# A fused attention and two-layer MLP kernel: the MLP's token tile changed from four chunks of 384 to three of 512

**Profiler page.** One profiled execution on the slowest core, in us unless ns is written; L12 is line 12 of the kernel. 1 busy time (PEld: TensorE's weight loads), 2 busy tenths in 40 slices (PEclk: granted clock), 3 DMA queues, 4 the chain that ended last, 5 costly groups with the idle time before them and its releaser, 6 DMA issues.

```text
span 816.6 us, 14970 instructions
## 1 busy us (share of the span) xinstructions
PE 776.9 (95%) x4368; PEld 730.6 (89%) x4368; DVE 732.6 (90%) x843; ACT 614.6 (75%) x1257; POOL 616.1 (75%) x575
## 2 busy tenths in 40 slices
PE   4899999999999999999999999998999999999997
PEld 4799999999988988999999999987888999999995
DVE  3688889888886999999799889999999999998996
ACT  2688888888886677766667676787878778777774
POOL 2556686677624999998699879989987777776774
PEclk8899999999999999999999999999999999999999
DMA  7637556565620232000000002222101001001001
GB/s 197 160 83 182 144 123 170 138 147 128 135 60 1 78 104 78 2 1 1 0 0 0 0 1 78 78 78 78 53 1 40 1 1 39 0 0 39 0 0 39
DMA packets 35753, 50.13 MB, mean 61 GB/s; under 512 B 3840, under 2 KB 20480, under 8 KB 35712
## 3 DMA queue, kind: packets, MB, share of 16 engines
q1 hardware_dynamic: 35712, 49.63, 23.5%
HBM read 26.42 MB, written 3.15 MB: 36 GB/s over the span
## 4 chain that ended last, share of the span: by engine, by line
PE 35%; POOL 16%; DVE 11%; issue 3%; ACT 2%; POOLq 0%; DVEq 0%; ACTq 0%
DVE t_d L895 7%; PE bank L540 6%; PE bank L541 6%; PE bank L539 6%; POOL t_u L1017 4%; POOL t_g L1020 4%; POOL g_lo L1037 3%; PE bank L566 3%; PE bank L568 3%; PE bank L567 3%; PE bank L574 3%; PE bank L575 3%; PE bank L576 3%; POOL w_b L1055 2%; DVE t_g L898 2%
## 5 line engine op out<-in xcount | busy, mean ns | idle before, releaser
L1037 POOL TENSOR_TENSOR g_lo<-t_g,g_hi 128x384 fp32r<-128x384 f32 x128 | 131.9, 1031 | 71.7 <-ACT g_hi L719 71.7
L885 DVE RECIPROCAL t_d<-t_d 128x384 f32<-128x384 f32 x64 | 162.6, 2541 | 8.7 <-ACT t_d L698 8.5
L895 DVE RECIPROCAL t_d<-t_d 128x384 f32<-128x384 f32 x64 | 162.3, 2537 | 1.3 <-POOL t_d L1029 1.3
L800 DVE TENSOR_SCALAR_CACHE_REDUCE prob<-ps_s 128x768 f32<-128x768 f32 x96 | 91.7, 955 | 23.9 <-PE ps_s L440 20.4
L719 ACT ACTIVATE g_hi<-t_g 128x384 fp32r<-128x384 f32 x128 | 66.8, 522 | 55.3 <-DVE t_g L898 52.9
L541 PE MATMUL bank<-x_hi,w_b 128*128 (+1 forms) x320 | 108.0, 337 | 0.0
L540 PE MATMUL bank<-x_lo,w_b 128*128 (+1 forms) x320 | 107.9, 337 | 0.0
L539 PE MATMUL bank<-x_hi,w_b 128*128 (+1 forms) x320 | 107.9, 337 | 0.0
L606 ACT ACTIVATE prob<-prob,nmax 128x768 f32<-128x768 f32 x96 | 90.4, 942 | 12.3 <-DVE prob L800 12.3
L811 DVE TENSOR_TENSOR pt_lo<-ps_t,pt_hi 128x384 fp32r<-128x384 f32 x160 | 81.5, 550 | 12.4 <-ACT pt_hi L624 11.7
L624 ACT ACTIVATE pt_hi<-ps_t 128x384 fp32r<-128x384 f32 x160 | 70.0, 491 | 28.7 <-PE ps_t L455 28.3
(11 more groups left out here) (123 smaller groups left out, 2305.5 us busy)
## 6 DMA issues: line engine op xcount, KB each, us to landing
w_raw<-moe_w_in_dram SPq DMA_DIRECT2D x32, 256.0 KB, 2.7
w_raw<-moe_w_out_dram SPq DMA_DIRECT2D x32, 256.0 KB, 2.7
q_raw<-q_dram SPq DMA_DIRECT2D x8, 384.0 KB, 4.2
k_raw<-k_dram SPq DMA_DIRECT2D x8, 384.0 KB, 4.6
qb<-q_hi SPq DMA_DIRECT2D x16, 192.0 KB
qa<-q_hi SPq DMA_DIRECT2D x16, 192.0 KB
qb<-q_lo SPq DMA_DIRECT2D x16, 192.0 KB
kb<-k_hi SPq DMA_DIRECT2D x16, 192.0 KB
```

What stands on the lines that cost most here:

```text
L800: nc.vector.tensor_scalar(prob[:, t % 3, :].rearrange("p (o k) -> p o k", o=2), ps_s[:, t % 2, :, 0:HALF], MASKED, FAR, ALU.min, ALU.min, ...
L885: nc.vector.reciprocal(t_d[:, j, :], t_d[:, j, :]).then_inc(rc_ok, 1)
L895: nc.vector.reciprocal(t_d[:, j, :], t_d[:, j, :]).then_inc(rc_ok, 1)
L1037: tt(g_lo[:, f % 4, :], t_g[:, f % 2, :], g_hi[:, f % 4, :].bitcast(F32), ALU.subtract).then_inc(gl_ok, 1)
```

**Starting point.**

- median of 3 executions: 818.8 us (818.66 to 820.35)
- profiled execution: time, span: 818.42 us, 816.6 us
- TensorE matmul busy: 776.9 us (95%)
- VectorE busy: 732.6 us (90%)
- ScalarE busy: 614.6 us (75%)
- GpSimd busy: 616.1 us (75%)
- both kinds of reciprocal on VectorE, 64 each: 162.6 and 162.3 us

**Reference program.**

```python
x = attention(q, k, v, mask=q_bucket == k_bucket)      # (2*768, 512)
h = x @ w_in                                           # layer 1
sp = np.where(h > 20.0, h, np.log1p(np.exp(np.minimum(h, 20.0))))
x = (h * np.tanh(sp)) @ w_out
h = x @ w_in2                                          # layer 2
P = a[0] + a[1]*h + a[2]*h**2 + a[3]*h**3
Q = 1.0 + abs(b[0])*abs(h) + abs(b[1])*h**2
out = (P / (Q + 1e-06)) @ w_out2
```

**Change tried.** The chunks become 512 tokens wide, three to a layer; the middle one takes 256 tokens of each batch, as a strided operand. With 512 columns a bank is full, and the first sums rotate through three banks in place of four. The fourth, bank 2, takes the result of the reciprocal, which was written over its SBUF operand before. The buffer t_h is gone: layer 1 copies the hidden tile into t_g, and layer 2 overwrites t_u. The buffer t_d is single. y_f is larger, and the attention's spare buffers lie in it. The loops over the middle chunks are written out.

```diff
-CH = 2 * B
+TOK = 512
+CH = B * S // TOK
+CT = TOK // P
...
-        x_hi = sb("x_hi", [P, CH * KT, HALF], F32R)
-        x_lo = sb("x_lo", [P, CH * KT, HALF], F32R)
+        x_hi = sb("x_hi", [P, PAIRS, S], F32R)
+        x_lo = sb("x_lo", [P, PAIRS, S], F32R)
         w_raw = sb("w_raw", [P, 2, 2, 512], F32)
-        y_f = sb("y_f", [P, KT, HALF], F32)
+        y_f = sb("y_f", [P, KT, TOK], F32)
         w_a = sb("w_a", [P, WRES, 4, 512], F32R)
+        y_a = y_f[:].rearrange("p m t -> p (m t)")[:, 0:4 * HALF].rearrange("p (o k) -> p o k", o=4)
+        pj = y_f[:, KT - 1, 0:2 * P].rearrange("p (n m) -> p n m", n=2)
...
-        t_h = sb("t_h", [P, 2, HALF], F32, mlp)
-        t_e = sb("t_e", [P, 2, HALF], F32, mlp)
-        t_u = sb("t_u", [P, 2, HALF], F32, mlp)
-        t_d = sb("t_d", [P, 2, HALF], F32, mlp)
-        t_g = sb("t_g", [P, 2, HALF], F32, mlp)
-        g_hi = sb("g_hi", [P, 4, HALF], F32R, mlp)
-        g_lo = sb("g_lo", [P, 4, HALF], F32R, mlp)
+        t_e = sb("t_e", [P, 2, TOK], F32, mlp)
+        t_u = sb("t_u", [P, 2, TOK], F32, mlp)
+        t_g = sb("t_g", [P, 2, TOK], F32, mlp)
+        t_d = sb("t_d", [P, TOK], F32, mlp)
+        g_hi = sb("g_hi", [P, 4, TOK], F32R, mlp)
+        g_lo = sb("g_lo", [P, 4, TOK], F32R, mlp)
         w_b = sb("w_b", [P, FT - WRES, 4, 512], F32R, mlp)
         bank = [ps(f"bank{i}", [512], mlp) for i in range(8)]
-        hid = [bank[i] for i in (7, 0, 1, 2)]
         acc = bank[3:7]
+        inverse = bank[2]
...
+        def hid(layer, c, f):
+            return bank[(7, 0, 1)[number(layer, c, f) % 3]]
+
+        def tokens(x, c, k):
+            if c == 1:
+                return x.rearrange("p (b k) s -> p b k s", b=B)[:, :, k, TOK:S]
+            return x[:, k + KT * (c // 2), 0:TOK]
+
+        def like_tokens(y, c):
+            return y.rearrange("p (b t) -> p b t", b=B) if c == 1 else y
...
         def all_steps(eng, step, tail):
-            for f in range(FT):
-                step(0, 0, f, first_splits.get(f))
-            with eng.Fori(1, CH - 1) as c:
+            for c in range(CH):
                 for f in range(FT):
-                    step(0, c, f, None)
-            for f in range(FT):
-                step(0, CH - 1, f, second_splits.get(f))
-            for f in range(FT):
-                step(1, 0, f, second_splits.get(FT + f))
-            with eng.Fori(1, CH) as c:
+                    step(0, c, f, (first_splits.get(f) if opening(c) else
+                                   second_splits.get(f) if c == CH - 1 else None))
+            for c in range(CH):
                 for f in range(FT):
-                    step(1, c, f, None)
+                    step(1, c, f, second_splits.get(FT + f) if opening(c) else None)
             tail()
...
-                if layer == 1 and not (opening(c) and f < 4):
-                    pe.wait_ge(th_ok, n - TILES - 3)
-                elif layer == 1 or not (opening(c) and f < 4):
-                    pe.wait_ge(h_cp, n - 3)
-                z = hid[f % 4][:, 0:HALF]
+                if n >= TILES + 3:
+                    pe.wait_ge(th_ok, n - TILES - 2)
+                elif n >= 3:
+                    pe.wait_ge(h_cp, n - 2)
+                z = hid(layer, c, f)[:, :]
                 for k in range(KT):
                     whi = w_tile(f, 0)[:, k * P:(k + 1) * P]
                     wlo = w_tile(f, 1)[:, k * P:(k + 1) * P]
-                    mm(z, whi, x_hi[:, c * KT + k, :], start=k == 0, stop=False)
-                    mm(z, whi, x_lo[:, c * KT + k, :], start=False, stop=False)
-                    x = mm(z, wlo, x_hi[:, c * KT + k, :], start=False, stop=k == KT - 1)
+                    hi, lo = tokens(x_hi, c, k), tokens(x_lo, c, k)
+                    mm(z, whi, hi, start=k == 0, stop=False)
+                    mm(z, whi, lo, start=False, stop=False)
+                    x = mm(z, wlo, hi, start=False, stop=k == KT - 1)
...
             def copy_hidden(c, f):
                 n, j = number(0, c, f), f % 2
                 act.wait_ge(min_ok, n + 1)
-                if not (opening(c) and f < 2):
-                    act.wait_ge(hu_ok, n - 1)
-                fn(t_h[:, j, :], hid[f % 4][:, 0:HALF], ACT.Copy).then_inc(h_cp, 1)
+                if n >= 2:
+                    act.wait_ge(gl_ok, n - 1)
+                fn(t_g[:, j, :], hid(0, c, f)[:, :], ACT.Copy).then_inc(h_cp, 1)
...
                 act.wait_ge(u_ok, n + 1)
-                if not (opening(c) and f < 2):
-                    act.wait_ge(g_ok, n - 1)
-                fn(t_d[:, j, :], t_u[:, j, :], ACT.Identity, bias=cst[:, 0:1]).then_inc(d_ok, 1)
+                if n >= 1:
+                    act.wait_ge(rc_ok, n)
+                fn(t_d[:], t_u[:, j, :], ACT.Identity, bias=cst[:, 0:1]).then_inc(d_ok, 1)
...
-                x = hid[f % 4][:, 0:HALF]
+                x = hid(1, c, f)[:, :]
                 act.wait_ge(g1_ok, TILES + n + 1)
                 act.wait_ge(g_ok, TILES + n - 1)
                 fn(t_u[:, j, :], x, ACT.Square).then_inc(sq_ok, 1)
                 fn(t_e[:, j, :], x, ACT.Abs, scale=ab[:, 4:5]).then_inc(poly_ok, 1)
                 act.wait_ge(sq_ok, n + 1)
-                fn(t_d[:, j, :], t_u[:, j, :], ACT.Identity, bias=cst[:, 1:2], scale=ab[:, 7:8]).then_inc(poly_ok, 1)
+                if n == 0:
+                    act.wait_ge(rc_ok, TILES)
+                else:
+                    act.wait_ge(dd_ok, n)
+                fn(t_d[:], t_u[:, j, :], ACT.Identity, bias=cst[:, 1:2], scale=ab[:, 7:8]).then_inc(poly_ok, 1)
                 chunk_before(1, c, f)
                 act.wait_ge(gl_ok, TILES + n - 1)
                 fn(t_g[:, j, :], t_u[:, j, :], ACT.Identity, bias=ab[:, 1:2], scale=ab[:, 3:4]).then_inc(poly_ok, 1)
-                fn(t_h[:, j, :], t_u[:, j, :], ACT.Identity, bias=ab[:, 0:1], scale=ab[:, 2:3]).then_inc(poly_ok, 1)
+                act.wait_ge(poly_ok, 4 * n + 3)
+                fn(t_u[:, j, :], t_u[:, j, :], ACT.Identity, bias=ab[:, 0:1], scale=ab[:, 2:3]).then_inc(poly_ok, 1)
...
                 dve.wait_ge(d_ok, n + 1)
-                nc.vector.reciprocal(t_d[:, j, :], t_d[:, j, :]).then_inc(rc_ok, 1)
+                if opening(c) and f == 0:
+                    dve.wait_ge(mx_ok, HEADS * QT)
+                    dve.wait_ge(ex_ok, HEADS * QT)
+                else:
+                    dve.wait_ge(g_ok, n)
+                nc.vector.reciprocal(inverse[:, :], t_d[:]).then_inc(rc_ok, 1)
                 dve.wait_ge(rc_ok, n + 1)
                 dve.wait_ge(hu_ok, n + 1)
-                tt(t_g[:, j, :], t_g[:, j, :], t_d[:, j, :], ALU.mult).then_inc(g_ok, 1)
+                tt(t_g[:, j, :], t_g[:, j, :], inverse[:, :], ALU.mult).then_inc(g_ok, 1)
...
                 n, j = number(0, c, f), f % 2
                 dve.wait_ge(poly_ok, 4 * n + 4)
-                tt(t_g[:, j, :], hid[f % 4][:, 0:HALF], t_g[:, j, :], ALU.mult).then_inc(th_ok, 1)
+                tt(t_g[:, j, :], hid(1, c, f)[:, :], t_g[:, j, :], ALU.mult).then_inc(th_ok, 1)
                 dve.wait_ge(dd_ok, n + 1)
-                nc.vector.reciprocal(t_d[:, j, :], t_d[:, j, :]).then_inc(rc_ok, 1)
+                dve.wait_ge(g_ok, TILES + n)
+                nc.vector.reciprocal(inverse[:, :], t_e[:, j, :]).then_inc(rc_ok, 1)
                 dve.wait_ge(rc_ok, TILES + n + 1)
                 dve.wait_ge(pp_ok, n + 1)
-                tt(t_g[:, j, :], t_g[:, j, :], t_d[:, j, :], ALU.mult).then_inc(g_ok, 1)
+                tt(t_g[:, j, :], t_g[:, j, :], inverse[:, :], ALU.mult).then_inc(g_ok, 1)
...
-                tt(t_g[:, j, :], t_h[:, j, :], t_u[:, j, :], ALU.mult).then_inc(hu_ok, 1)
+                tt(t_g[:, j, :], t_g[:, j, :], t_u[:, j, :], ALU.mult).then_inc(hu_ok, 1)
...
-                tt(t_d[:, j, :], t_d[:, j, :], t_e[:, j, :], ALU.add).then_inc(dd_ok, 1)
+                tt(t_e[:, j, :], t_d[:], t_e[:, j, :], ALU.add).then_inc(dd_ok, 1)
                 low_hidden(*back(1, c, f, 1))
                 pool.wait_ge(th_ok, n + 1)
-                tt(t_g[:, j, :], t_g[:, j, :], t_h[:, j, :], ALU.add).then_inc(pp_ok, 1)
+                tt(t_g[:, j, :], t_g[:, j, :], t_u[:, j, :], ALU.add).then_inc(pp_ok, 1)
```

More of the change, by code:

```diff
@@ L110, in build @@
         tab = sb("tab", [P, P + 2], F32, att)
-        pj = sb("pj", [P, 2, P], F32, att)
         pjm = sb("pjm", [P, 4, P], F32R, att)
@@ L180, in build @@
         o_cp = sem("o_cp")
-        o_st = [sem(f"o_st{m}") for m in range(OT)]
+        o_st = [sem(f"o_st{m}") for m in range(CT)]
         half_cols = [slice(0, HALF), slice(HALF, S)]
@@ L239, in ahead @@
                 work(*following(i, s), t - QT)
-        def x_slot(pair, half):
-            return half * PAIRS + pair
         def all_steps(eng, step, tail):
-            for f in range(FT):
-                step(0, 0, f, first_splits.get(f))
-            with eng.Fori(1, CH - 1) as c:
+            for c in range(CH):
                 for f in range(FT):
-                    step(0, c, f, None)
```

(58 more changed lines are left out.)

**After the run.** Change in run time: -2.9%.

The changed kernel takes 795.23 us (median of 4; 793.63 to 796.36) against 818.73 us; the ratio is 0.9711, with a 95% interval of 0.9689 to 0.9733. That is 23.5 us less.

A forecast was written before the change was run, and what follows sets the result against it. The prediction took TensorE to bound the MLP where no weights are split, with stall to be won where they are. From 818.8 us it took 9 of recovered stall and added 2.8 for the drain: 812.6, predicted as 812.5, range 803 to 824.

The forecast's parts named there:

- All three terms of the sum: TensorE's own work 0, stall recovered where weights are split 9 us, longer drain at the end plus 2.8 us.
- TensorE's own work: MLP matmuls: price nearly with the columns, columns unchanged, 48 steps replace 64; change put at 0, within 3 us either way.
- TensorE bounds the undisturbed MLP: MLP where no weights are split: TensorE busy throughout from 400 to 440 us, a 384-column matmul every 0.173 us.
- The stall in the stretches that split weights: Both MLP stretches splitting weights: TensorE loses 12 us, some 5 of it from 560 to 590 us; 9 recovered.
- VectorE's multiply falls from 1.05 us: Layer 2, reciprocal in PSUM: multiply falls toward 0.55, making VectorE's step 4.8 us against TensorE's 5.5 at 512 columns.
- The splits are a fixed number beside longer steps: MLP weight splits: their number stays while TensorE's steps lengthen from 4.15 to about 5.5 us, a reason for recovered stall.
- The longer drain costs 2.8 us: Kernel's end: four closing outputs become 48 matmuls in place of 36, adding 2.8 us.
- The strongest way to slower: Loop through ScalarE, GpSimd and VectorE exceeds TensorE's step, say 5.75 us for 96 steps: 836 us; slower given 0.17.

**Why the prediction was wrong, and what made the kernel faster.**

The prediction was 812.5 us, with a range of 803 to 824; the measured time is 795.2. The direction was right and the size was not: 6 us were forecast and 23.5 came.

The main cause is the reciprocal's place in PSUM, together with the width that makes room for its effect. With four chunks of 384 and the reciprocal in SBUF, the rest of the change (three banks, one t_d, no loops) took 820.3 us, and with the bank 806.75: 13.5 us. With three chunks of 512 it took 819.6 us in SBUF and 796.1 us in the bank with the same waits: 23.5 us. The width alone, in SBUF, was worth 0.7 us; with the bank it was worth 11.5 us. Neither part alone gives the whole. In both cases the wider matmuls save the same 6.9 us in the MLP part; in SBUF the stall of TensorE grows by 4.8 us beside it (24.8 to 29.6), and with the bank it falls by 5.5 (10.7 to 5.2).

All three terms of the sum missed to the same side. TensorE's own work was put at 0 and gave 6.9 us; the stall where weights are split was to give 9 and gave 14.5; the end of the kernel was to cost 2.8 and, with the rest of layer 2, gave 3.3.

Point by point:

- *TensorE bounds the undisturbed MLP.* Right. In the middle of layer 1 and in layer 2 behind its first chunk the stall is 0.1 and 0.5 us after the change.
- *TensorE's own work stays, within 3 us.* Wrong. Two starts of 384-column matmuls lie 0.1752 us apart and of 512-column ones 0.2304, so a column costs 0.456 and then 0.450 ns. Over all the MLP's matmuls (2,304 of 384 and 576 of 512 columns before, 2,304 of 512 after) that is 536.4 us and 530.8, 5.5 us less. In the MLP part behind the attention it is 532.2 and 525.3, 6.9 us less, because the 24 matmuls that run ahead of it are wider now. The prediction took 0.17 and 0.24 us from single pairs of starts with two decimals, where a mean over hundreds was to be had.
- *The stall in the stretches that split weights is 12 us, of which 9 come back.* This is the main step that failed, the term on which the gain was built, and it was mis-sized: the stall in these stretches was 19.1 us (8.8 in the first chunk of layer 1, 10.3 in the first chunk of layer 2), and 14.5 of it came back. With 3.7 us in the rest of layer 2 the stall was 22.9 us in all. It fell to 5.2, so 17.7 us came back. Only 30 us of one stretch were priced from a row, and the rest was guessed at.
- *VectorE's multiply falls from 1.05 us toward the price of a multiply that reads a bank, 0.7 us at 512 columns.* Right: 687 ns. But it was used as one reason for the 9 us, not as a cause with a price of its own. Over the kernel the multiply by the reciprocal went from 110.8 to 66.0 us and the weight splits on VectorE from 39.6 to 28.2 us; all 26 splits took about 1.50 us or more before, and they take 0.68 to 1.84 us after.
- *The splits are a fixed number beside longer steps.* True, but worth nothing alone: with SBUF at 512 tokens the stall was 29.6 us, more than the 24.8 at 384. The collisions grow too: in layer 1 VectorE's multiply by the reciprocal, from SBUF, took 1.39 us for 512 columns and 0.73 for 384. The slack that the longer steps give shows only once VectorE is relieved.
- *The longer drain costs 2.8 us.* Wrong, in two ways. The second sums of layer 2 take 576 matmuls of 512 columns before and after and are already in TensorE's own work, so a longer drain adds only what it stalls. And the stall fell: from the start of the last first-sum matmul to the end of the last matmul it is 13.6 us before and 14.0 after, with 45 and 60 matmuls behind it. Before, these waited twice for g_lo from GpSimd and stalled by 2.8 us; after, they run in a row. The two waits in the kernel before (start us, duration us; idle us before it and what ended it):

```profile
807.58 0.50 PE L574 MATMUL bank<-w_b,g_hi 128*128 128x512 f32 x1 [1.29 <-POOL g_lo L1037]
...
811.10 0.50 PE L574 MATMUL bank<-w_b,g_hi 128*128 128x512 f32 x1 [1.18 <-POOL g_lo L1037]
```
- *The strongest way to slower, a loop of the buffers above TensorE's step, 836 us.* It did not come: at 384 tokens the three banks and single buffers cost 1.5 us, and at 512, with the bank, TensorE stalls by 0.6 us in all outside the two stretches that split weights.

Why the bank helps is shown in part. With 512 tokens and the reciprocal in SBUF, a VectorE multiply with two SBUF inputs that starts beside a GpSimd operation ends 0.55 us after it (GpSimd's from 339.47 to 340.76 us, VectorE's from 339.77 to 341.31); so did all 87 multiplies of the 96 that took over 0.7 us. With the bank the same multiply took 0.69 us each time, and 82 of the 96 started beside a GpSimd operation. That such time on VectorE stalls TensorE is shown too: needless VectorE operations on the bank, 0.53 us in each of the 96 steps, cost 8.3 us, and 59 us of them laid out much as the multiply's extra time in SBUF cost 11.4 us. That is half of the 23.5. The other half lies for the most part (10.4 of 12.8 us of stall) in the last chunk of layer 1 and the first of layer 2, where layer 2's weights are split and where VectorE, with SBUF, was busy 9 us longer than in the run with the 59 us of pads. Over the kernel its 26 splits took 1.36 us each, against 0.88 in the run with the pads, and GpSimd was busy longer as well. Which of these it is stays open.

**What to carry to other kernels.**

When an elementwise operation with two SBUF inputs has a mean well above its shortest, look at what GpSimd runs beside it, and try to put one of the two inputs in a spare PSUM bank: here that took the operation from 1.05 us for 384 columns to 0.69 for 512, and was worth 13.5 to 23.5 us of 819. Price a stall over all stretches that have it, as length minus matmuls times the usual distance, and not from one window; and where TensorE bounds the kernel, do not add a longer end to the sum when its matmuls are already counted. Whether a wider tile pays can hang on another engine: measure two parts of a change in all four combinations, since here the width was worth 0.7 us without the bank and 11.5 with it.

**What was not expected of the hardware.**

- With the reciprocal in SBUF, VectorE's multiply on two SBUF inputs and GpSimd's operations did not share time, but followed each other: 1.53 us = about 1.0 us until GpSimd's end and 0.55 us after it, in all 87 long ones between 0.545 and 0.559 us. At 384 columns, in the kernel before, the tail is 0.41 to 0.42 us. Alone, the multiply of 512 columns takes 0.69 us. In the profile the wait shows as busy time of VectorE and not as idle time.
- The wait goes both ways: in the same kernel a GpSimd add that takes 1.29 us took 1.75 when it started at 561.73 us, inside VectorE's multiply (561.39 to 562.32).
- The reciprocal itself did not care where it writes: a mean of 3,350 ns to the bank and of 3,337 to 3,341 ns to SBUF, for 512 columns.
